# Gate logits formed as rows of tokens, and where the first expert's first hidden sums stand

## The chip, the cores and the metric

The kernel runs on one core of a Trainium2 chip. The metric is the device time of one execution in microseconds (us); lower is better. A core has TensorE (matmuls), VectorE, ScalarE and GpSimd (elementwise work), and SyncE, which issues the DMAs. In profiles they are PE (PEld is its weight load), DVE, ACT, POOL and SP.

## The reference

```python
x = attention(q, k, v, centroids)        # clustered mask, 1536 tokens x 512
h = x @ w_in                             # 512 -> 2048
g = (a0 + a1*h + a2*h**2 + a3*h**3) / (1 + |b0|*|h| + |b1|*h**2 + 1e-6)
x = g @ w_out                            # 2048 -> 512
logits = x @ w_gate                      # 512 -> 8
P = np.exp(logits - logits.max())        # 1536 x 8
for _ in range(8):
    P /= P.sum(1, keepdims=True) + 1e-9  # over experts
    P /= P.sum(0, keepdims=True) + 1e-9  # over tokens
    P *= N / E
out = 0
for e in range(8):
    out += P[:, e:e+1] * (np.maximum(x @ w1[e], 0) @ w2[e])
```

## The kernel before, in words

Everything is computed in float32 quality from pairs of rounded parts: a value is a high part (`...h`) and a low part (`...l`), and a product takes three matmuls (high with high, high with low, low with high). Activations lie transposed, features on the partitions and tokens on the free axis. Tokens come in four chunks of 384 (`HS`); a chunk holds three tiles of 128 tokens, so there are twelve tiles.

There are three stages. Attention comes first. The second is the rational MLP: for every chunk c and feature block f (16 of them), `hidden(c, f)` is twelve matmuls into PSUM bank f % 4, ScalarE and VectorE work out g, and `mlp_out(c, f)` is twelve matmuls that add g times `w_out` into banks 4 to 7. TensorE runs `hidden` four blocks ahead of `mlp_out`. For one block VectorE executes seven operations (`newton_a`, `quad`, `newton_b`, `numer_a`, `quotient`, `numer_b`, `g_low`); five of them read two tensors from SBUF and two read one operand from PSUM. `g_low(f)` waits for ScalarE's `g_hi(f)`, which waits for `mlp_out(f-2)` and for `quotient(f)`; `mlp_out(f)` waits for `g_low(f)`. VectorE counts the reads of a hidden block in `hid_read`.

The third stage is the mixture of eight experts. An expert has eight units s, each four quarters of hidden sums (`H`) and six output tiles (`Y`). The first expert uses plain sums: `plain_quarter(s, q)` is twelve matmuls of 384 tokens into bank q, ScalarE takes the ReLU (`hidden_hi`), VectorE the low part (`hidden_lo`), and a quarter's bank comes free when its low part is done. In the last four steps of the last MLP chunk, where no further `hidden` is left, TensorE issues the four quarters of unit 0. The order of the first expert is written out by hand: H1, H2, H3, Y0, Y1, H4, ... (`FIRST_PLAN`).

The gate logits before: `gate_tile(tt)` makes the x tile of 128 tokens the stationary operand and moves the 16 columns of `wgs` (high and low part of the eight gate columns) past it, eight matmuls with 16 columns each, accumulated in the free part of banks 4 and 5. Nine tiles are issued after `mlp_out(3, f)` for f = 3 to 11, the last three in a row after quarter 1 of unit 1 of the first expert. VectorE then adds the halves (`gate_start`), takes the maximum, GpSimd reduces it over partitions (`partition_all_reduce`), ScalarE takes the exponential (`gate_exp`), and eight rounds (`sinkhorn_round`) follow on VectorE, with one `partition_all_reduce` on GpSimd in each. A round stands after each `hidden_lo` from unit 1, quarter 2 on. The first output tile of the first expert waits for the gate.

Each engine runs its own list in order. GpSimd's around the change: `w1_part(0,0)` (from hidden block 9 of the last chunk on), `w2_part(0,0)`, `w1_part(0,1)` (after hidden block 15), then a wait for the whole MLP, `w2_part(0,1)`, the reduction of the maximum, the eight reductions of the rounds, `w1_part(0,2)` and so on. A `w1_part` is two `TENSOR_SCALAR` for the high part and two `TENSOR_TENSOR` (line 1402) for the low part; a `w2_part` is one of each. SyncE's list loads the raw weights of part j+1 once the low parts of part j are done.

## Time and profile before

| | us |
|---|---|
| median of 3 runs | 1548.17 |
| lowest, highest | 1546.44, 1548.43 |
| the profiled execution's own time | 1548.05 |
| its span | 1546.1 |
| PE busy | 1527.8 (99%) |
| DVE busy | 1050.3 (68%) |
| ACT busy | 582.6 (38%) |
| POOL busy | 556.8 (36%) |

The profile is one execution. Its span runs from the first to the last instruction; the execution's own time is 1.95 us more. Times of rows are counted from the span's start. Starts of pipelined matmuls lie closer together than their durations, so the cost of a matmul in a stream is read from the distance between starts. In the span the last MLP chunk ends at 546.94 us, and the rest is the eight experts.

### The profile page before, as it was taken

The numbers are of one execution on the slowest core, as the hardware profiler recorded it, in microseconds if no ns is written. First come the engines' busy times: TensorE is split into PE (matmuls) and PEld (weight loads), VectorE is DVE, ScalarE is ACT, GpSimd is POOL, SyncE is SP. The second block draws the span as 40 slices with busy tenths as digits, with TensorE's granted clock in tenths as the row PEclk, the third lists the DMA queues.
The fourth block names the chain that finished last, engine by engine and source line by source line (L and its number), as shares of the span: only waits on it lengthen the run. The fifth ranks groups of instructions, "written<-read, shape, count | busy, mean of one in ns | idle before, by whom it ended". The sixth has DMA issues, their size and how long they took to land.

```text
span 1546.1 us, 25017 instructions
## 1 busy us (share of the span) xinstructions
PE 1527.8 (99%) x8305; PEld 1418.9 (92%) x8305; DVE 1050.3 (68%) x1828; ACT 582.6 (38%) x1219; POOL 556.8 (36%) x402
## 2 busy tenths in 40 slices
PE   8999999999999999999999999999999999999999
PEld 8998889999999998999999989989999999999997
DVE  6888887999888855355656556656565656565655
ACT  6888888878777520221111111111111111111111
POOL 3455653010001114984253252442432434425320
PEclk9999999999999999999999999999999999999999
DMA  4776764100000101010110110101101101011002
GB/s 128 181 183 163 184 173 130 68 1 1 1 1 28 42 14 40 16 55 15 41 55 14 41 42 27 41 14 41 41 27 42 41 27 42 14 41 55 14 14 82
DMA packets 74722, 84.28 MB, mean 55 GB/s; under 512 B 6768, under 2 KB 53008, under 8 KB 74640
## 3 DMA queue, kind: packets, MB, share of 16 engines
q1 hardware_dynamic: 74640, 83.33, 19.2%
q8 instruction: 34, 0.56, 0.1%
q14 instruction: 48, 0.39, 0.1%
HBM read 54.65 MB, written 3.19 MB: 37 GB/s over the span
## 4 chain that ended last, share of the span: by engine, by line
PE 89%; DVE 3%; issue 2%; SPq 2%; ACT 2%; DMA 1%; POOL 1%; ACTq 0%; POOLq 0%; DVEq 0%
PE ps L789 11%; PE ps L790 11%; PE ps L791 11%; PE ps L680 9%; PE ps L679 9%; PE ps L678 9%; PE ps L715 3%; PE ps L716 3%; PE ps L717 3%; PE ps L633 3%; PE ps L635 3%; PE ps L634 3%; PE ps L606 2%; PE ps L590 2%; PE ps L547 1%
## 5 line engine op out<-in xcount | busy, mean ns | idle before, releaser
L1355 DVE SCALAR_TENSOR_TENSOR acc<-ps,gate,acc 128x512 f32<-128x512 f32 x372 | 278.9, 750 | 186.6 <-PE ps L791 186.6
L789 PE MATMUL ps<-w2h,hh 128*128 128x512 f32 x768 | 299.1, 389 | 0.7 <-DVE acc L1352 0.7
L791 PE MATMUL ps<-w2h,hl 128*128 128x512 f32 x768 | 299.0, 389 | 0.0
L790 PE MATMUL ps<-w2l,hh 128*128 128x512 f32 x768 | 299.0, 389 | 0.0
L1010 ACT ACTIVATE hh<-ps 128x384 fp32r<-128x384 f32 x256 | 119.7, 491 | 371.2 <-PE ps L680 210.5
L1318 DVE SCALAR_TENSOR_TENSOR hl<-ps,hh 128x384 fp32r<-128x384 f32 x256 | 141.4, 553 | 96.6 <-ACT hh L1010 90.5
L1048 ACT ACTIVATE p1s<-ps 128x384 f32<-128x384 f32 x56 | 27.6, 492 | 452.9 <-PE ps L680 452.9
L791 PEld LDWEIGHTS ps<-w2h,hl 128*128 128x128 f32 x768 | 144.2, 188 | 30.3
L789 PEld LDWEIGHTS ps<-w2h,hh 128*128 128x128 f32 x768 | 144.2, 188 | 29.1 <-DVE acc L1352 1.1
L790 PEld LDWEIGHTS ps<-w2l,hh 128*128 128x128 f32 x768 | 144.2, 188 | 28.0
L680 PE MATMUL ps<-XTh,w1l 128*128 128x384 f32 x448 | 150.7, 336 | 0.0
L1550 POOL TENSOR_SCALAR w1h<-raw 128x1792 fp32r<-128x1792 f32 x28 | 47.9, 1710 | 285.1 <-PE ps L680 284.7
L679 PE MATMUL ps<-XTl,w1h 128*128 128x384 f32 x448 | 149.9, 335 | 0.0
L678 PE MATMUL ps<-XTh,w1h 128*128 128x384 f32 x448 | 149.7, 334 | 0.0
L1402 POOL TENSOR_TENSOR w1l<-raw,w1h 128x1792 fp32r<-128x1792 f32 (+2 forms) x34 | 121.7, 3583 | 2.6
L680 PE MATMUL ps<-th,w1l 128*128 128x384 f32 x336 | 113.6, 338 | 0.0
L679 PE MATMUL ps<-tl,w1h 128*128 128x384 f32 x336 | 113.3, 337 | 0.0
L678 PE MATMUL ps<-th,w1h 128*128 128x384 f32 x336 | 112.7, 335 | 0.0
L1145 DVE TENSOR_TENSOR PTl<-ps,PTh 128x384 fp32r<-128x384 f32 x192 | 97.5, 549 | 15.4 <-ACT PTh L900 13.8
L1117 DVE TENSOR_REDUCE small<-ps 128x1 f32<-128x768 f32 x96 | 91.4, 953 | 14.3 <-PE ps L573 14.3
L1562 POOL TENSOR_SCALAR w2h<-raw 128x1024 fp32r<-128x1024 f32 x32 | 34.1, 1065 | 171.4 <-PE ps L791 138.2
L900 ACT ACTIVATE PTh<-ps 128x384 fp32r<-128x384 f32 x192 | 84.3, 486 | 27.6 <-PE ps L606 26.6
(173 smaller groups left out, 3412.7 us busy)
## 6 DMA issues: line engine op xcount, KB each, us to landing
raw<-in_w SPq DMA_DIRECT2D x64, 256.0 KB, 3.2
raw<-in_w SPq DMA_DIRECT2D x32, 512.0 KB, 3.6
K<-KH SPq DMA_DIRECT2D x30, 192.0 KB, 4.2
Q<-QH SPq DMA_DIRECT2D x30, 192.0 KB, 4.7
win_raw<-in_w_in SPq DMA_DIRECT2D x16, 256.0 KB, 3.8
Kraw<-in_kT SPq DMA_DIRECT2D x8, 384.0 KB, 3.1
Qraw<-in_qT SPq DMA_DIRECT2D x8, 384.0 KB, 4.3
vraw<-in_v SPq DMA_DIRECT2D x8, 384.0 KB, 3.2
```

The lines of the kernel that those rows point to most:

```text
L678: pe.matmul(o, ah, xh[:, k, :], start=(start and k == 0), stop=False, skip_group_check=True)
L679: pe.matmul(o, ah, xl[:, k, :], start=False, stop=False, skip_group_check=True)
L680: last = pe.matmul(o, al, xh[:, k, :], start=False, stop=(k == 1), skip_group_check=True)
L789: pe.matmul(o, lh, w2h[b][:, fh, :], start=(fh == 0), stop=False)
L790: pe.matmul(o, lh, w2l[b][:, fh, :], start=False, stop=False)
L791: last = pe.matmul(o, ll, w2h[b][:, fh, :], start=False, stop=(fh == 1))
L1010: act.activation(hh[hbuf(e, s)][:, fh, thalf, :], ps[:, bank, 0:HS], ACT.Relu).then_inc(h_hi, 1)
L1117: dve.tensor_reduce(nmx(b * QT + t), ps[:, 2 * (t % 2):2 * (t % 2) + 2, 0:HS], AX.XY, ALU.max, negate=True).then_inc(max_done, 1)
L1145: dve.tensor_tensor(PTl[sl], ps[:, 4 + a, 0:HS].rearrange("p (k q) -> p k q", k=3), PTh[sl].bitcast(F32), ALU.subtract).then_inc(pt_lo, 1)
L1318: dve.scalar_tensor_tensor(out=hl[hb][:, fh, thalf, :], in0=ps[:, q, 0:HS], scalar=0.0, in1=hh[hb][:, fh, thalf, :].bitcast(F32), op0=ALU.max,
L1355: dve.scalar_tensor_tensor(out=acc[:, tt, :], in0=y, scalar=g, in1=acc[:, tt, :], op0=ALU.mult, op1=ALU.add).then_inc(y_added, 1)
L1402: return pool.tensor_tensor(dst, x, hi.bitcast(F32), ALU.subtract)
```

## The change

The stationary and the moving operand of the gate product change places. `gate_rows(c)` makes the 16 gate columns stationary and moves a chunk's 384 tokens past them: eight matmuls of 384 columns into 16 partitions of a bank of its own (banks 0, 1, 2 and 5). ScalarE copies each 16 x 384 result to SBUF (`gate_copy`), and `gate_transposes` turns it back in twelve transposes of 16 x 128 into bank 4, from which `gate_start` reads as before. The first three chunks' rows take the place of quarters 0 to 2 of unit 0 in steps f = 12, 13 and 14 of the last MLP chunk; quarter 0 moves to f = 15, and quarters 1 to 3, the last chunk's rows and the transposes stand between the MLP and H1. All rounds of the gate now stand ahead of a `hidden_lo`, from unit 1, quarter 0 on. `w2_part(0,1)` gets tiles of its own (`w2h_e`, `w2l_e`) and loses its wait for the end of the MLP.

```diff
--- before.py
+++ after.py
@@ -82,10 +82,10 @@
             return got, start
 
 
-        (XTh, XTl, ab, babs, wgf, wgs), o_win = pack(
+        (XTh, XTl, ab, babs, wgf, wgs, id16), o_win = pack(
             0, ("XTh", [P, B, DT, S], F32R), ("XTl", [P, B, DT, S], F32R),
             ("ab", [P, 4], F32), ("babs", [P, 3], F32), ("wgf", [P, DT, E], F32),
-            ("wgs", [P, DT, 2 * E], F32R))
+            ("wgs", [P, DT, 2 * E], F32R), ("id16", [P, 2 * E], F32))
         (winh, winl), o_free = pack(o_win, ("winh", [P, FT, DT, P], F32R), ("winl", [P, FT, DT, P], F32R))
 
 
@@ -160,6 +160,10 @@
         (w1h_e, _, w1l_e), _ = pack(
             o_win + 19456, ("w1h_e", [P, 4, 2, P], F32R), ("w1_gap", [P, 5120 // 4], F32), ("w1l_e", [P, 4, 2, P], F32R))
         (hh3, hl3), _ = pack(o_free, ("hh3", [P, 2, 2, HS], F32R), ("hl3", [P, 2, 2, HS], F32R))
+        (w2h_e,), _ = pack(o_win + 23552, ("w2h_e", [P, 2, DM], F32R))
+        (w2l_e,), _ = pack(o_win + 32768, ("w2l_e", [P, 2, DM], F32R))
+        (gate_ra,), _ = pack(o_win + 4096, ("gate_ra", [P, 2, HS], F32))
+        (gate_rb,), _ = pack(o_win + 50176, ("gate_rb", [P, 2, HS], F32))
         w1h, w1l, w2h, w2l = (w1h0, w1h1), (w1l0, w1l1), (w2h0, w2h1), (w2l0, w2l1)
         hh, hl = (hh0, hh1, hh2, hh3), (hl0, hl1, hl2, hl3)
         th, tl = (th0, th1), (tl0, tl1)
...
@@ -317,9 +322,21 @@
                 return FIRST_FREE[s] * YU
             return ((e * NU + s) - 1) * YU
 
-        def gate_logit(tt):
-
-            return ps[:, 4 + tt // QT, HS + (tt % QT) * 2 * E:HS + (tt % QT + 1) * 2 * E]
+        GATE_BANK = (0, 1, 2, 5)
+
+        def gate_row(c):
+
+            return (gate_ra, gate_rb)[c // 2][0:2 * E, c % 2, :]
+
+        def plain_bank(s, q):
+
+            return (q + 3) % 4 if s == 0 else q
+
+        def w2_of(e, j):
+
+            if isinstance(e, int) and e == 0 and j == 1:
+                return w2h_e, w2l_e
+            return w2h[j % 2], w2l[j % 2]
 
         def w1_free(e, j):
 
@@ -416,6 +433,7 @@
             load_v(0)
             sp.dma_start(ab[:], a_d).then_inc(const_in, 16)
             sp.dma_start(bwork[:, 0:2], b_d).then_inc(const_in, 16)
+            sp.dma_start(id16[0:2 * E, :], ident_d[0:2 * E, 0:2 * E]).then_inc(const_in, 16)
             sp.dma_start(wgf[:], w_gate.rearrange("(k p) e -> p k e", p=P)).then_inc(const_in, 16)
             def pair_loads(m, nxt):
 
@@ -643,10 +661,15 @@
                 if q == 0:
                     pe.wait_ge(w1_lo, j + 1)
                 wh, wl = (w1h_e, w1l_e) if j == 1 else (w1h[b], w1l[b])
-                if s == 0:
-                    pe.wait_ge(hid_read, (NCH - 1) * FT + 12 + q + 1)
-                at_least(pe, h_lo, 4 * (s - 1) + q + 1)
-                o = ps[:, q, 0:HS]
+                if s == 0 and q == 0:
+                    pe.wait_ge(hid_read, NCH * FT)
+                elif s == 0:
+                    pe.wait_ge(gate_copied, q)
+                elif s == 1:
+                    pe.wait_ge(h_lo, min(q + 2, 4))
+                else:
+                    pe.wait_ge(h_lo, 4 * (s - 1) + q + 1)
+                o = ps[:, plain_bank(s, q), 0:HS]
                 for kh in range(2):
                     slot = ((A11, A12), (S1, A22))[fh][kh] - 1
                     for k in range(2):
@@ -717,17 +740,31 @@
                     last = pe.matmul(o, woutl(f)[:, ds_], gh[:, f % 2, :], start=False, stop=(f == FT - 1))
                 last.then_inc(mlp_done, 1)
 
-            def gate_tile(tt):
-
-                b, ts = tt // QT, slice((tt % QT) * P, (tt % QT + 1) * P)
-                if tt == 0:
+            def gate_rows(c):
+
+                if c == 0:
                     pe.wait_ge(wg_ready, 2)
-                pe.wait_ge(x2_lo, (tt // CT + 1) * DT)
-
+                if c < NCH - 1:
+                    pe.wait_ge(hid_read, (NCH - 1) * FT + 12 + c + 1)
+                    pe.wait_ge(x2_lo, (c + 1) * DT)
+                else:
+                    pe.wait_ge(x2_lo, c * DT + 2)
                 for k in range(DT):
+                    if c == NCH - 1 and k >= 2:
+                        pe.wait_ge(x2_lo, c * DT + k + 1)
                     for m, xt_ in enumerate((XTh, XTl)):
-                        last = pe.matmul(gate_logit(tt), xt_[:, b, k, ts], wgs[:, k, :], start=False,
-                                         stop=(k == DT - 1 and m == 1), skip_group_check=True)
+                        last = pe.matmul(ps[0:2 * E, GATE_BANK[c], 0:HS], wgs[:, k, :], x_chunk(xt_, c, k),
+                                         start=(k == 0 and m == 0), stop=(k == DT - 1 and m == 1))
+                last.then_inc(gate_rowed, 1)
+
+            def gate_transposes():
+
+                for tt in range(NT):
+                    c, i = tt // CT, tt % CT
+                    if i == 0:
+                        pe.wait_ge(gate_copied, c + 1)
+                    last = pe.transpose(ps[:, 4, tt * 2 * E:(tt + 1) * 2 * E], gate_row(c)[:, i * P:(i + 1) * P],
+                                        id16[0:2 * E, :])
                 last.then_inc(gate_logits, 1)
 
             def mlp_chunk(c, more):
@@ -739,11 +776,11 @@
                             pe.wait_ge(xt_hi, BH // 2)
                             pe.wait_ge(xt_lo, BH // 2)
                         hidden(c + 1, f + AHEAD - FT)
+                    elif f + AHEAD - FT < NCH - 1:
+                        gate_rows(f + AHEAD - FT)
                     else:
-                        plain_quarter(0, f + AHEAD - FT)
+                        plain_quarter(0, 0)
                     mlp_out(c, f)
-                    if not more and 3 <= f < 3 + NT - CT:
-                        gate_tile(f - 3)
 
             def first_hidden(t):
 
@@ -775,32 +812,35 @@
 
                 j, c = UNITS[s]
                 u = e * NU + s
-                b, hb = j % 2, hbuf(e, s)
+                hb = hbuf(e, s)
+                w2hi, w2lo = w2_of(e, j)
                 pe.wait_ge(h_lo, 4 * (u + 1))
                 pe.wait_ge(w2_lo, e * NJ + j + 1)
                 for i in range(YU):
                     at_least(pe, y_added, u * YU + i - 3)
                     if isinstance(e, int) and e == 0 and s == 0 and i == 0:
-                        pe.wait_ge(sk_step, 2)
+                        pe.wait_ge(sk_step, 1)
                     o = ps[:, 4 + (s * YU + i) % 4, :]
                     thalf, t = i // CT, i % CT
                     for fh in range(2):
                         lh, ll = (x[hb][:, fh, thalf, t * P:(t + 1) * P] for x in (hh, hl))
-                        pe.matmul(o, lh, w2h[b][:, fh, :], start=(fh == 0), stop=False)
-                        pe.matmul(o, lh, w2l[b][:, fh, :], start=False, stop=False)
-                        last = pe.matmul(o, ll, w2h[b][:, fh, :], start=False, stop=(fh == 1))
+                        pe.matmul(o, lh, w2hi[:, fh, :], start=(fh == 0), stop=False)
+                        pe.matmul(o, lh, w2lo[:, fh, :], start=False, stop=False)
+                        last = pe.matmul(o, ll, w2hi[:, fh, :], start=False, stop=(fh == 1))
                     last.then_inc(y_done, 1)
 
             def first_expert():
+                plain_quarter(0, 1)
+                gate_rows(NCH - 1)
+                plain_quarter(0, 2)
+                gate_transposes()
+                plain_quarter(0, 3)
                 for kind, s in expert_plan(0):
                     if kind == "Y":
                         expert_out(0, s)
                         continue
                     for q in range(4):
                         plain_quarter(s, q)
-                        if s == 1 and q == 1:
-                            for tt in range(NT - CT, NT):
-                                gate_tile(tt)
 
             def expert(e):
                 for kind, s in expert_plan(e):
@@ -1009,18 +1049,23 @@
                 fh, thalf = QUARTERS[q]
                 act.activation(hh[hbuf(e, s)][:, fh, thalf, :], ps[:, bank, 0:HS], ACT.Relu).then_inc(h_hi, 1)
 
-            def plain_hidden(s):
+            def plain_hidden(s, quarters):
 
                 at_least(act, y_done, hbuf_free(0, s))
-                for q in range(4):
+                for q in quarters:
                     act.wait_ge(plain_done, 4 * s + q + 1)
-                    hidden_hi(0, s, q, q)
-                    if s == 1 and q == 1:
-                        gate_exp()
+                    hidden_hi(0, s, q, plain_bank(s, q))
+
+            def gate_copy(c):
+
+                act.wait_ge(gate_rowed, c + 1)
+                act.activation(gate_row(c), ps[0:2 * E, GATE_BANK[c], 0:HS], ACT.Copy).then_inc(gate_copied, 1)
 
             def split_sums(c):
 
                 act.wait_ge(t_sum, 4 * c + 4)
+                if c == 0:
+                    act.wait_ge(y_done, 4 * YU)
                 act.activation(th[c][:, T1, :, :], xs[:, 0, :, :], ACT.Copy).then_inc(t_hi, 1)
                 act.activation(th[c][:, T4:T2 + 1, :, :], xs[:, 2:4, :, :], ACT.Copy).then_inc(t_hi, 1)
 
@@ -1030,10 +1075,16 @@
                 act.activation(xblock(XTh, c, 0, 1), xs[:, 1, :, :], ACT.Copy).then_inc(t_hi, 1)
 
             def first_expert():
-                plain_hidden(0)
+                for c in range(NCH - 1):
+                    gate_copy(c)
+                plain_hidden(0, (0,))
                 x2_hi_part(NCH - 1)
+                plain_hidden(0, (1,))
+                gate_copy(NCH - 1)
+                plain_hidden(0, (2, 3))
+                gate_exp()
                 for s in range(1, NU):
-                    plain_hidden(s)
+                    plain_hidden(s, range(4))
                     if s == 5:
                         split_sums(0)
                         split_t3(0)
...
@@ -1356,20 +1409,22 @@
                                          op0=ALU.mult, op1=ALU.add).then_inc(y_added, 1)
 
             def first_expert():
-                for q in range(4):
-                    hidden_lo(0, 0, q)
+                hidden_lo(0, 0, 0)
                 x2_lo_part(NCH - 1)
                 gate_pads()
+                hidden_lo(0, 0, 1)
+                hidden_lo(0, 0, 2)
+                gate_start()
+                hidden_lo(0, 0, 3)
+                gate_exponent()
                 r = 0
                 for kind, s in expert_plan(0):
                     if kind == "H":
                         for q in range(4):
-                            if s == 1 and q == 2:
-                                gate_start()
-                            hidden_lo(0, s, q)
-                            if (s, q) >= (1, 2) and r < SINK:
+                            if r < SINK:
                                 sinkhorn_round(r)
                                 r += 1
+                            hidden_lo(0, s, q)
                     else:
                         for i in range(YU):
                             add_output(0, s, i)
@@ -1554,14 +1609,14 @@
             def w2_part(e, j):
 
                 n = e * NJ + j
-                b = j % 2
                 pool.wait_ge(raw2_in, (n + 1) * 16)
                 if not (isinstance(e, int) and e == 0 and j < 2):
                     pool.wait_ge(y_done, w1_free(e, j) * YU)
                 carry_wait()
-                pool.tensor_scalar(w2h[b][:], raw2[:], 1.0, 0.0, ALU.mult, ALU.add).then_inc(w2_hi, 1)
+                hi, lo = w2_of(e, j)
+                pool.tensor_scalar(hi[:], raw2[:], 1.0, 0.0, ALU.mult, ALU.add).then_inc(w2_hi, 1)
                 pool.wait_ge(w2_hi, n + 1)
-                lo_part(w2l[b][:], raw2[:], w2h[b][:]).then_inc(w2_lo, 1)
+                lo_part(lo[:], raw2[:], hi[:]).then_inc(w2_lo, 1)
 
             def token_sums(c):
 
@@ -1594,7 +1649,6 @@
             w1_part(0, 0)
             w2_part(0, 0)
             w1_part(0, 1)
-            pool.wait_ge(mlp_done, NCH * FT)
             w2_part(0, 1)
 
             pool.wait_ge(sk_max, 1)
```

## Rows read from the trace of the kernel before

**Rows 1.** The page: TensorE's busy time (share, instructions), and the chain by engine.
```profile
PE 1527.8 (99%) x8305; PEld 1418.9 (92%) x8305; DVE 1050.3 (68%) x1828; ACT 582.6 (38%) x1219; POOL 556.8 (36%) x402
...
PE 89%; DVE 3%; issue 2%; SPq 2%; ACT 2%; DMA 1%; POOL 1%; ACTq 0%; POOLq 0%; DVEq 0%
```
**Rows 2.** Waits of TensorE: us in total, times, longest.
```profile
PE ps L789 <- DVE acc L1352: 0.7, 1, 0.7
```
**Rows 3.** Timeline of TensorE, last MLP chunk: start, duration, engine, line.
```profile
524.22 0.17 PE L729 MATMUL ps<-wgs,XTh 128*128 128x16 f32 x1
...
529.31 0.17 PE L729 MATMUL ps<-wgs,XTh 128*128 128x16 f32 x1
...
534.40 0.33 PE L655 MATMUL ps<-XTh,w1h 128*128 128x384 f32 x1
...
538.58 0.33 PE L655 MATMUL ps<-XTh,w1h 128*128 128x384 f32 x1
```
**Rows 4.** Timeline of TensorE, first expert from the last gate tiles to H4.
```profile
551.10 0.17 PE L729 MATMUL ps<-wgs,XTh 128*128 128x16 f32 x1
...
553.99 0.67 PE L655 MATMUL ps<-XTh,w1h_e 128*128 128x384 f32 x1
...
557.44 0.34 PE L655 MATMUL ps<-XTh,w1h_e 128*128 128x384 f32 x1
...
559.52 0.34 PE L655 MATMUL ps<-XTh,w1h 128*128 128x384 f32 x1
...
576.16 0.39 PE L789 MATMUL ps<-w2h,hh 128*128 128x512 f32 x1
...
592.81 0.39 PE L789 MATMUL ps<-w2h,hh 128*128 128x512 f32 x1
...
593.49 0.34 PE L655 MATMUL ps<-XTh,w1h 128*128 128x384 f32 x1
```
**Rows 5.** Windows of TensorE: stretch, length, busy (instructions), granted clock, DMA share, GB/s.
```profile
202.70:203.95 1.25, 1.25 (x13) 1.00 1.00 214
...
555.00:556.00 1.00, 1.00 (x4) 0.50 0.00 0
```
**Rows 6.** Timeline of TensorE in the attention stage: small matmuls and transposes.
```profile
202.70 1.42 PE L547 MATMUL ps<-cB,Kraw 128*128 x12
203.95 0.85 PE L606 MATMUL ps<-ident,Pb 128*128 128x128 f32 x6
```
**Rows 7.** Timeline of GpSimd, `w2_part(0,0)` in the last MLP chunk.
```profile
501.45 1.36 POOL L1562 TENSOR_SCALAR w2h<-raw 128x1024 fp32r<-128x1024 f32 x1
502.90 2.56 POOL L1402 TENSOR_TENSOR w2l<-raw,w2h 128x1024 fp32r<-128x1024 f32 x1
```
**Rows 8.** Timeline of VectorE beside it and two blocks later.
```profile
501.82 1.40 DVE L1159 SCALAR_TENSOR_TENSOR TB<-TA,babs,TB 128x384 f32<-128x384 f32 x1
503.14 2.73 DVE L1171 SCALAR_TENSOR_TENSOR TA<-TB,TA 128x384 f32<-128x384 f32 x1
...
507.45 0.56 DVE L1196 SCALAR_TENSOR_TENSOR gl<-TC,gh 128x384 fp32r<-128x384 f32 x1
...
511.06 0.56 DVE L1196 SCALAR_TENSOR_TENSOR gl<-TC,gh 128x384 fp32r<-128x384 f32 x1
```
**Rows 9.** Timeline of GpSimd, the maximum's reduction; in brackets the idle time before.
```profile
557.49 0.38 POOL L1601 PARTITION_ALL_REDUCE sk<-sk  x1 [6.63 <-issue]
```
**Rows 10.** Timeline of VectorE, the maximum and two rounds' distance.
```profile
554.54 0.25 DVE L1294 TENSOR_REDUCE sk<-sk 128x1 f32<-128x96 f32 x1
...
558.95 0.56 DVE L1318 SCALAR_TENSOR_TENSOR hl<-ps,hh 128x384 fp32r<-128x384 f32 x1 [0.89 <-ACT hh L1010]
...
561.71 0.56 DVE L1318 SCALAR_TENSOR_TENSOR hl<-ps,hh 128x384 fp32r<-128x384 f32 x1
```
**Rows 11.** Timeline of ScalarE, the exponential and a ReLU.
```profile
558.09 0.38 ACT L1003 ACTIVATE gate<-sk 128x96 f32<-128x96 f32 x1 [6.30 <-DVE sk L1296]
...
559.72 0.49 ACT L1010 ACTIVATE hh<-ps 128x384 fp32r<-128x384 f32 x1 [0.88 <-PE ps L657]
```

More of the change, by code:

```diff
@@ L221, in build @@
         gate_ready = sem("gate_ready")
+        gate_rowed, gate_copied = sem("gate_rowed"), sem("gate_copied")
         gate_logits = sem("gate_logits")
@@ L240, in build @@
         stored = sem("stored")
-        NCONST = 3
+        NCONST = 4
         ROWS = 16 * 8
@@ L1288, in gate_start, with gate_exponent @@
             def gate_start():
-                for half in range(2):
-                    dve.wait_ge(gate_logits, (half + 1) * QT)
-                    chain(dve.tensor_reduce(lg[:, :, half * QT:(half + 1) * QT].rearrange("p e t -> p t e"),
-                                            ps[:, 4 + half, HS:HS + QT * 2 * E].rearrange("p (t r e) -> p t e r", r=2, e=E),
-                                            AX.X, ALU.add))
+                dve.wait_ge(gate_logits, 1)
+                chain(dve.tensor_reduce(lg.rearrange("p e t -> p t e"),
+                                        ps[:, 4, 0:NT * 2 * E].rearrange("p (t r e) -> p t e r", r=2, e=E),
+                                        AX.X, ALU.add))
                 dve.tensor_reduce(pmax, sk[:, 0:E * NT], AX.X, ALU.max).then_inc(sk_max, 1)
+            def gate_exponent():
                 dve.wait_ge(sk_gmax, 1)
@@ L1317, in hidden_lo @@
                 dve.wait_ge(h_hi, (e * NU + s) * 4 + q + 1)
-                dve.scalar_tensor_tensor(out=hl[hb][:, fh, thalf, :], in0=ps[:, q, 0:HS], scalar=0.0,
+                bank = plain_bank(s, q) if isinstance(e, int) and e == 0 else q
+                dve.scalar_tensor_tensor(out=hl[hb][:, fh, thalf, :], in0=ps[:, bank, 0:HS], scalar=0.0,
                                          in1=hh[hb][:, fh, thalf, :].bitcast(F32), op0=ALU.max,
```

## The prediction

> **What bounds the kernel now.** I read the busy times and the chain first: TensorE is busy 99% of the span and carries 89% of the chain [rows 1]. So a matmul's slot removed from TensorE is worth its distance between starts, as long as nobody is late behind it. Then I read TensorE's waits. From the last MLP chunk on there is one, 0.7 us in Y0, for VectorE's first scaled output [rows 2]. Then the timelines around the gate tiles, engine by engine, since there the change moves work of four engines. After H4 I found no step that the change touches and that is not released by TensorE, so from H4 on I let everything shift as a block.
>
> **What goes.** A step with a gate tile is 5.09 us long (524.22 to 529.31), one without 4.18 (534.40 to 538.58) [rows 3], so a tile costs 0.91; nine tiles are 8.19. The last three tiles, 24 matmuls in a row, take 551.10 to 553.99, 2.89 us. The quarter behind them (twelve matmuls of 384 columns) takes 553.99 to 557.44, 3.45 us; the next one 557.44 to 559.52, 2.08 [rows 4]: 1.37 lost. The granted clock shows why: 0.50 there, TensorE's lower level of 1.2 GHz, after the run of small matmuls [rows 5]. Together 4.26. The stall in Y0: twelve output tiles from 576.16 to 593.49 are 17.33, and 24 triples of matmuls at 0.68 (592.81 to 593.49) would be 16.32, so 1.01 is lost [rows 4]. It goes, because the eight rounds now end ahead of hidden low parts that TensorE has yet to wait for, and only then come outputs. Sum of what goes: 8.19 + 4.26 + 1.01 = 13.46.
>
> **What comes on TensorE.** Thirty-two matmuls of 384 columns. The trace of before has none with 16 columns in the stationary operand; the nearest rows are those with 128, at 2.08 / 12 = 0.173 apart [rows 4]. The moving side is the same, and it sets the distance. 32 x 0.173 = 5.54. Bounds: from the 0.111 of a gate matmul with 16 moving columns (0.91 / 8 is 0.114), 3.6 in all, to twice the moving time, 11, if nothing overlapped; I take 5.54. Twelve transposes, 16 moving columns of float32 against a 16 x 128 stationary operand: small matmuls of the attention stage stand 1.25 / 12 = 0.104 apart [rows 6], gate matmuls 0.11; twelve at 0.11 and 0.09 of refill behind them are 1.42 (1.2 to 1.8). Added: 6.96. Net so far: 13.46 - 6.96 = 6.50 gained.
>
> **What the moved wait of GpSimd costs.** `w2_part(0,1)` used to run after the MLP, beside VectorE operations that read PSUM. Now it runs right behind `w1_part(0,1)`, inside the MLP's last steps. The same pair of parts, (0,0), already stands in the MLP, and there VectorE's two-input SBUF operations are held: started at 501.82 one ends 0.41 after GpSimd's 501.45 operation ends (502.81), the one started at 503.14 ends 505.87, 0.41 after GpSimd's 505.46 [rows 7, 8]. So one such operation gets through per GpSimd operation. After that `g_low(8)` starts at 507.45 and the next block's at 511.06, 3.61 later [rows 8]: VectorE's own pace. The old step of 5.09 let it catch up at once; the new one of 4.18 gives back only 0.57 per step.
> I count from the end of `mlp_out(3, f)`, where the old gate tile starts; for f = 5 that is 524.22 - 5 x 5.09 = 498.75 [rows 3]. `g_low(8)` starts 8.70 after it and ends at 9.26, while TensorE will want it after two steps and a `hidden`, 8.36 + 2.09 = 10.45: no stall.  But VectorE is then 3.7 us behind where it could be, and at f = 13, five steps on, still 0.9. There GpSimd's second pair starts, in the same phase. Let T be the end of `mlp_out(3,11)`. The six GpSimd operations, alternating with one VectorE operation each (0.3 per turn), end at about T - 0.6, 0.1, 2.2, 3.2, 4.5 and 7.3. The held operation of block 14 ends at 7.7, and the rest of its step with `g_low(14)` takes 3.2 more: T + 10.9. TensorE wants it at T + 1.39 + 2.09 + 1.39 + 2.09 + 1.39 = 8.35. Stall 2.55 there, and 0.1 for `g_low(13)` (done at 4.95, wanted at 4.86): 2.65. `g_low(15)`, at about T + 13.7, is wanted at T + 15.2: nothing. Quarter 0's wait for all hidden reads is met at T + 10.2, before the stall ends. Bounds: nothing, if VectorE is in phase and the stretch is covered, to 3.5, if one more operation is caught.
>
> **What the rounds cost.** Let E be the end of the MLP. Quarter 1, rows, quarter 2, transposes, quarter 3: E + 6.25 + 1.39 + 1.42 = 9.06. The rows of the last chunk want its low parts, which came 2.7 us after the MLP's end; TensorE reaches the last of them at 3.1. Then ReLU 0.20 later for 0.49, low part 0.56, bias and exponential about 0.55 [rows 11]: the first round starts at E + 10.85. A round with its low part is 561.71 - 558.95 = 2.76, less the first one's small delay 2.72 [rows 10]. The low part of unit 2, quarter 3, stands behind eight rounds: E + 32.7. TensorE wants that bank at E + 9.06 + 11 x 2.08 = 31.9. So H3 stalls by 0.9, in its last two quarters (0 to 2.5: an empty cover is worth 2.7 per round). GpSimd's 6.63 us of idleness before the maximum's reduction [rows 9] now begins at about T + 7.3 and lies under the MLP.
>
> **What I cost at nothing.** ScalarE's first three gate copies (some 0.5 each, like its 0.49 for 128 x 384 [rows 11]) come between `g_hi(15)` at about T + 13.1 and the ReLU of quarter 0, and TensorE reads their banks only after the MLP, at T + 17.2; without that cover they would cost 1.5. The fourth copy stands a quarter's length (2.08) ahead of the transposes. The new wait of ScalarE for Y3 before it splits the token sums stands behind unit 5's ReLUs, which the plan issues after Y3. Behind GpSimd's earlier `w2_part` SyncE issues the next raw w2 earlier; its user waits for Y2. The 16 x 16 identity is one small load at the kernel's start, ahead of the gate weights on SyncE's list, and it is read 500 us later. The Y0 wait for the gate counts one step fewer and is long met.
>
> **The sum.** 13.46 - 6.96 - 2.65 - 0.90 = 2.95 gained on the profiled execution's 1548.05: 1545.1. That execution lies 0.12 under the median of the runs, so the forecast stands for the median too.
>
> **The rivals.**
> *No hold in the MLP's tail.* If VectorE has caught up by f = 13, or the alternation is gentler there, the 2.65 stays out: 13.46 - 6.96 - 0.90 = 5.6, 1542.4. For it: all slacks but one are positive. Against it: rows 7 and 8, and no cover of 0.91 per step any more.
> *The clock falls behind the transposes.* The rise and fall of before hung on 24 small matmuls in 2.89 us; the new run is twelve in 1.4 us. If it falls all the same, 1.37 and some 0.2 in the run itself come back, in front of the first round: 2.95 - 1.55 = 1.4 gained, 1546.65. Against it: twelve small matmuls and six transposes in the attention stage (202.70 to 204.6) ran at granted clock 1.00 [rows 5, 6].
> The Trainium skill's page "TensorE: Matmul & The Clock Gate", Part 4, says that a transpose does not count as TensorE work in the way a matmul does, which speaks for a fall here. By it the time would be 1546.65; the attention rows do not bear it out for a run of this length.
> *GpSimd isn't ready for the maximum (the slower side).* The 6.63 us of idleness before the reduction lasted 2.7 beyond the maximum (554.54 + 0.25 to 557.49) [rows 9, 10]. If it begins when the maximum arrives and not when GpSimd's last tensor operation ends, the reduction ends at E + 8.0 + 6.63 + 0.38 = 15.0, the first round starts at 15.65 instead of 10.85, and all 4.8 is on the path: 1549.9. It turns the sign once the idleness starts later than E + 6.1 (6.1 + 6.63 + 0.38 + 0.65 is 2.95 beyond 10.85). Against it: before, it began at 550.86, when the low part of w2 ended, 3.7 before the maximum existed.
> *The rows do not stream like other matmuls.* A 16-column stationary operand with a full-length pass has no row here; at 0.25 apart they would cost 2.5 more, 1547.6.
>
> **How the numbers follow.** Forecast 0.48, no hold 0.20, clock 0.14, odd rows 0.08, GpSimd late 0.06, rest 0.04. The forecast's own spread is about 1 us either way, from the replay. The range reaches down to "no hold" and up to the odd rows. What can be told from no change is 0.2%, 3.1 us; the forecast lies on that edge. Half of its weight and all of "no hold" are faster, 0.45; the clock, the odd rows and the other half are within, 0.47; GpSimd late and some of the rest are slower, 0.08.
>
> **What the changed profile would show.** Steps of 4.18 from f = 3 on; 0.17 between row matmuls; a wait of TensorE for `gl` of 2 to 3 us at f = 13 or 14 and VectorE operations of 1 to 2.7 us beside `w2_e`; granted clock 1.0 from the MLP's end to H3; the reduction of the maximum within 0.2 us of it; a wait of H3's last quarters for `hl` of about 0.9; no wait in Y0. If TensorE shows no wait for `gl` I have misread the hold; if the first round starts later than 12 us after the MLP, a chain of the gate.

## The result and the profile after

The changed kernel takes 1543.99 us (median of 22 runs, 1541.71 to 1546.76), the kernel before on the same chip 1547.22 (22 runs, 1545.45 to 1550.67); the ratio is 0.9979, 95% interval 0.9972 to 0.9986. That is 3.2 us faster, interval 2.2 to 4.3; forecast was 1545.1 and a gain of 2.95. Measured again later, the changed kernel came out at 0.9980 (0.9968 to 0.9992).

The profiled execution of the changed kernel has a span of 1539.8 and an own time of 1541.78, 6.3 less than that of before. Half of this lies ahead of anything that the change works on. Four landmarks on TensorE show it: the first matmul of the MLP, the end of the MLP (E, the first matmul of the quarter behind it), the start of H4, and the last matmul. The first two fences are timelines of TensorE (start, duration, engine, line), of the kernel before and of the changed one, at these landmarks; E + 51.00 in the second is the H4 row.

```profile
258.61 0.33 PE L633 MATMUL ps<-XTh,winh 128*128 128x384 f32 x1
...
546.94 0.33 PE L655 MATMUL ps<-XTh,w1h_e 128*128 128x384 f32 x1
...
1542.49 0.39 PE L791 MATMUL ps<-w2h,hl 128*128 128x512 f32 x1
```

```profile
255.44 0.33 PE L651 MATMUL ps<-XTh,winh 128*128 128x384 f32 x1
...
535.02 0.33 PE L678 MATMUL ps<-XTh,w1h 128*128 128x384 f32 x1
...
569.66 0.39 PE L827 MATMUL ps<-w2h,hh 128*128 128x512 f32 x1
...
586.02 0.33 PE L678 MATMUL ps<-XTh,w1h 128*128 128x384 f32 x1
...
1536.20 0.39 PE L829 MATMUL ps<-w2h,hl 128*128 128x512 f32 x1
```

With the H4 row of before [rows 4], the stretches are:

| stretch, us | before | after | difference |
|---|---|---|---|
| start to the MLP's first matmul | 258.61 | 255.44 | -3.17 |
| MLP | 288.33 | 279.58 | -8.75 |
| E to H4 | 46.55 | 51.00 | +4.45 |
| H4 to the last matmul | 949.00 | 950.18 | +1.18 |

The first line is the attention stage. The change adds one small load there and shifts tiles by 64 bytes, and nothing else; the stage scatters from 255.4 to 261.0 over the thirteen traces of this case, and from 255.4 to 259.2 over the two of the changed kernel alone. Whether the change has a small part in it these traces don't show. So all that follows goes by stretches that start behind it. The other three sum to -3.12, which agrees with the medians.

What TensorE waits for now (us in total, times, longest). The Y0 wait of [rows 2] is gone, and two of the forecast ones are there:

```profile
PE ps L738 <- DVE gl L1247: 3.8, 2, 2.3
...
PE ps L678 <- DVE hl L1371: 0.3, 1, 0.3
```

1.5 of the 3.8 is a wait that before has too, at the start of a chunk. The new one is here, in TensorE's timeline (in brackets the idle time ahead and what ended it), with the row matmuls ahead of it 0.17 apart:

```profile
521.21 0.34 PE L756 MATMUL ps<-XTh,wgs 128*16 128x384 f32 x1
521.38 0.34 PE L756 MATMUL ps<-XTl,wgs 128*16 128x384 f32 x1
...
525.05 0.44 PE L738 MATMUL ps<-gh,wouth 128*128 128x384 f32 x1 [2.29 <-DVE gl L1247]
```

GpSimd and VectorE at that place, one fence each (start, duration, engine, line; `gl` is the output of `g_low`). Read them side by side: VectorE's operation from 517.84 lasts 2.19 instead of its usual 0.6, the one from 519.95 1.09, and `gl`, started at 522.95, ends at 525.00, 0.43 after GpSimd's 522.03 + 2.54.

```profile
516.00 0.84 POOL L1586 TENSOR_SCALAR w1h_e<-raw 128x768 fp32r<-128x768 f32 x1 [16.25 <-PE ps L653]
...
517.59 3.04 POOL L1457 TENSOR_TENSOR w1l_e<-raw,w1h_e 128x768 fp32r<-128x768 f32 x2
520.60 1.36 POOL L1617 TENSOR_SCALAR w2h_e<-raw 128x1024 fp32r<-128x1024 f32 x1
522.03 2.54 POOL L1457 TENSOR_TENSOR w2l_e<-raw,w2h_e 128x1024 fp32r<-128x1024 f32 x1
542.55 0.38 POOL L1655 PARTITION_ALL_REDUCE sk<-sk  x1 [17.97 <-DVE sk L1344]
```

```profile
517.84 2.19 DVE L1210 SCALAR_TENSOR_TENSOR TB<-TA,babs,TB 128x384 f32<-128x384 f32 x1
519.95 1.09 DVE L1222 SCALAR_TENSOR_TENSOR TA<-TB,TA 128x384 f32<-128x384 f32 x1
...
522.95 2.05 DVE L1247 SCALAR_TENSOR_TENSOR gl<-TC,gh 128x384 fp32r<-128x384 f32 x1
...
542.16 0.26 DVE L1344 TENSOR_REDUCE sk<-sk 128x1 f32<-128x96 f32 x1
...
545.49 0.35 DVE L1353 TENSOR_REDUCE sk<-gate 128x12 f32<-128x108 f32 x1 [0.44 <-ACT gate L1043]
```

The last two rows are the maximum, which its reduction on GpSimd follows at 542.55 without delay, and the first round, at E + 10.47. The transposes stand before both: 12 in 0.84 us (540.67 to 541.51), begun 0.10 later than a matmul would have been, and the matmul behind them takes 0.29 until the next start where 0.17 is usual, so 1.05 in all. The clock column of the windows (length, busy and instructions of each engine, then granted clock, DMA share, GB/s) stays at 1.00 through them and behind them:

```profile
540.40 0.34 PE L680 MATMUL ps<-XTh,w1l 128*128 128x384 f32 x1
540.67 0.54 PE L766 MATMUL ps<-id,gate_ra 16*128 16x16 f32 x6
541.06 0.52 PE L766 MATMUL ps<-id,gate_rb 16*128 16x16 f32 x6
541.51 0.45 PE L678 MATMUL ps<-XTh,w1h 128*128 128x384 f32 x1
541.80 0.34 PE L679 MATMUL ps<-XTl,w1h 128*128 128x384 f32 x1
```

```profile
540.60:541.60 1.00, 1.00 (x14) 0.91 (x13) 0.30 (x1) 0.49 (x1) 0.00 (x0) 1.00 0.00 0
541.60:546.00 4.40, 4.40 (x26) 4.40 (x27) 1.87 (x7) 0.89 (x3) 0.38 (x1) 1.00 0.00 0
```

### The profile page after: what moved, and what is told of

Same layout as the page of the kernel before. It is cut to its first block, busy times and chain, and to the rows that moved or that the text cites. A ratio compares the mean times of both kernels' runs of the same rounds, so it can differ in the third digit from the quotient of the medians.

```text
span 1539.8 us, 24918 instructions
## 1 busy us (share of the span) xinstructions
PE 1520.5 (99%) x8253; PEld 1406.7 (91%) x8253; DVE 1054.4 (68%) x1827; ACT 583.9 (38%) x1223; POOL 556.9 (36%) x402
## 4 chain that ended last, share of the span: by engine, by line
PE 88%; DVE 5%; issue 3%; ACT 2%; SPq 1%; DMA 1%; POOL 0%; ACTq 0%; POOLq 0%; DVEq 0%
PE ps L828 11%; PE ps L829 11%; PE ps L827 11%; PE ps L703 9%; PE ps L701 9%; PE ps L702 9%; PE ps L624 3%; PE ps L738 3%; PE ps L740 3%; PE ps L653 3%; PE ps L739 3%; PE ps L651 3%; PE ps L652 3%; PE ps L608 2%; PE ps L565 1%
## 5 line engine op out<-in xcount | busy, mean ns | idle before, releaser
L829 PE MATMUL ps<-w2h,hl 128*128 128x512 f32 x744 | 290.5, 390 | 0.0
L828 PE MATMUL ps<-w2l,hh 128*128 128x512 f32 x744 | 290.4, 390 | 0.0
L827 PE MATMUL ps<-w2h,hh 128*128 128x512 f32 x744 | 289.4, 389 | 0.0
L829 PEld LDWEIGHTS ps<-w2h,hl 128*128 128x128 f32 x744 | 139.6, 188 | 29.2
L828 PEld LDWEIGHTS ps<-w2l,hh 128*128 128x128 f32 x744 | 139.6, 188 | 28.1
L827 PEld LDWEIGHTS ps<-w2h,hh 128*128 128x128 f32 x744 | 139.7, 188 | 27.8
L624 PE MATMUL ps<-ident,Pb 128*128 128x128 f32 x576 | 84.3, 279 | 8.6 <-DVE PTl L1196 8.6
```

Source lines behind the costliest of these rows:

```text
L624: last = pe.transpose(ps[:, 4 + a, k * P:(k + 1) * P], Pb[:, t1 % 2, a, k * P:(k + 1) * P], ident[:])
L827: pe.matmul(o, lh, w2hi[:, fh, :], start=(fh == 0), stop=False)
L828: pe.matmul(o, lh, w2lo[:, fh, :], start=False, stop=False)
L829: last = pe.matmul(o, ll, w2hi[:, fh, :], start=False, stop=(fh == 1))
```

## The experiments

All ratios are to the kernel before, on the same chip and in the same session; brackets hold 95% intervals. E, H4 and the stretches are as in the table.

**The kernel before, once more, and with its tiles moved.** The second edit does one small part of the change alone: the 64-byte tile at the head of the memory plan moves every tile behind it. It is never used.

```
-        (XTh, XTl, ab, babs, wgf, wgs), o_win = pack(
+        (XTh, XTl, ab, babs, wgf, wgs, id16), o_win = pack(
...
+            ("wgs", [P, DT, 2 * E], F32R), ("id16", [P, 2 * E], F32))
```

> The kernel before once more, as a control. The two profiled executions (before 1546.1 us of span, after 1539.8) differ by 6.3 us, the medians by 3.2. My theory: the 3 us too many are not of the change but of the attention stage, where the first matmul of the MLP starts at 258.61 us before and at 255.44 after. Then this run shows the MLP's first matmul anywhere between 255 and 260, and the stretch from it to the end of the MLP again 288.3 and from there to H4 46.55, within 0.3. Rival: the change moved the attention stage (it adds one DMA and shifts tiles by 64 bytes). Then this run starts its MLP at 258 to 259 again.

> The kernel before with nothing but the new 64-byte tile id16 in the first pack, so that every tile behind it lies 64 bytes further on, as after the change. In the MLP a step without gate tile is 4.18 us before and 4.16 after; over 64 steps this is 1.1 us that my sum did not have (first MLP matmul to MLP end: 288.33 to 279.58, 8.75 gained, 7.65 forecast). If the place of the tiles makes it, this run has steps of 4.16 and that stretch is 287.2; the attention stage may move too. If it comes with the execution or with other parts of the change, the steps stay at 4.18 and the stretch at 288.3.

Measured: the repeat 0.9995 [0.9984, 1.0005], its stretches 288.32, 46.58 and 948.99, within 0.03 of before: the stretches are exact to a few hundredths, where whole executions are not. The moved tiles: 0.9990 [0.9980, 1.0001], MLP 286.97 (a step of 24 matmuls takes 4.16 instead of 4.18), H4 to the end 950.19. So -1.36 and +1.19 of the table's differences belong to the place of the tiles and not to the gate. Against this kernel the change is worth -7.39 in the MLP and +4.45 between E and H4.

A by-product: in this execution the clock did not fall behind the 24 gate matmuls. These are its windows over the stretch that answers to [rows 5] and its wait that answers to [rows 2]:

```profile
550.00:552.00 2.00, 2.00 (x18) 2.00 (x18) 0.56 (x4) 0.00 (x0) 0.00 (x0) 1.00 0.67 244
...
554.00:556.00 2.00, 2.00 (x13) 2.00 (x12) 0.15 (x1) 0.18 (x1) 0.38 (x1) 1.00 0.00 0
```

```profile
PE ps L789 <- DVE acc L1352: 1.4, 1, 1.4
PE ps L655 <- DVE hl L1318: 0.3, 1, 0.3
```

and still E to H4 was 46.55. The 24 gate matmuls and the quarter behind them took 4.76 us, 1.59 less than before; TensorE gave 0.83 of it back in H3, where it now waits for `hl` (0.3 of that is idle time, the rest late starts behind it), reached Y0 0.75 earlier than before and lost that in Y0. So the stretch of before was set by the gate's chain on GpSimd and VectorE, and the clock's fall beside it cost nothing by itself.

**The second w2 pair of GpSimd held back**, first until the MLP's end (the wait that the change removed), then until VectorE's last `g_low`:

```
             w1_part(0, 1)
+            pool.wait_ge(mlp_done, NCH * FT)     # or: pool.wait_ge(g_lo, NCH * FT)
             w2_part(0, 1)
```

> The changed kernel with one part undone: the second w2 part on GpSimd waits for the end of the MLP again (it keeps its own tiles). Theory (GpSimd's operations hold VectorE's two-input ones): TensorE's wait for gl at f = 13, 2.46 us in the changed kernel, shrinks to 0.5 to 0.8, since the pair of w1 is still there, so the MLP ends 1.7 to 2.0 earlier; but GpSimd's 6.6 us of idleness before the maximum's reduction then begins 3.9 after the MLP's end and ends at 10.5 instead of before 7.5, the first round starts about 0.5 to 0.8 later after the MLP, and the stretch MLP end to H4 grows from 51.0 to 51.7. Net 1.1 us faster than the changed kernel. Rival (VectorE is late at f = 13 by its own pace and the first pair alone): the wait stays above 2 us and the kernel gets slower by the later round, 0.7.

> As the run before, but the second w2 part waits for the last g_lo of the MLP, 3 to 4 us ahead of its end, where VectorE has no two-input SBUF operation left. Theory: the wait for gl at f = 13 shrinks to 0.5 to 0.8 as well, and the idleness of 6.6 us before the reduction ends at about 6.6 after the MLP's end, ahead of the maximum (7.4), so the first round keeps its distance: MLP end to H4 stays 51.0. Net 1.8 us faster than the changed kernel (1542.2 against 1544.0 in the medians), 5.0 faster than before. Rival: as above, wait above 2 us, no gain.

Measured with the wait for the MLP: 0.9964 [0.9952, 0.9975]. The wait for `gl` at f = 13 is 0.48 (of the changed kernel the expectation gives 2.46, by how late the step is; its idle time is 2.29). MLP 277.72, so 1.86 less than after; E to H4 52.31, 1.31 more. GpSimd's timeline tells why:

```profile
533.70 1.06 POOL L1617 TENSOR_SCALAR w2h_e<-raw 128x1024 fp32r<-128x1024 f32 x1 [12.96 <-PE ps L740]
534.84 2.40 POOL L1457 TENSOR_TENSOR w2l_e<-raw,w2h_e 128x1024 fp32r<-128x1024 f32 x1
544.12 0.38 POOL L1656 PARTITION_ALL_REDUCE sk<-sk  x1 [6.88 <-issue]
```

The maximum was ready at 540.70 in that execution, and its reduction began 3.4 later, 6.88 after the last tensor operation; the first round started at E + 11.82 instead of E + 10.47, later than the 0.5 to 0.8 expected, and its 1.35 came out as four waits of TensorE for `hl` (1.2 together) in place of one of 0.3.

Measured with the wait for `g_low`: 0.9957 [0.9943, 0.9970]. MLP 277.80, E to H4 50.96, all of the 1.78 kept: the w2 parts end at 537.25 and the reduction at 544.59 is released by the maximum, 7.34 later:

```profile
533.72 1.05 POOL L1617 TENSOR_SCALAR w2h_e<-raw 128x1024 fp32r<-128x1024 f32 x1 [9.25 <-DVE gl L1247]
534.86 2.39 POOL L1457 TENSOR_TENSOR w2l_e<-raw,w2h_e 128x1024 fp32r<-128x1024 f32 x1
544.59 0.38 POOL L1656 PARTITION_ALL_REDUCE sk<-sk  x1 [7.34 <-DVE sk L1344]
```

Left at f = 13 is a wait of 0.48. So the hold by the second pair was worth 1.8. The ratios differ by more, 0.9979 to 0.9957 or 3.4 us; the clock falls that are told further down could be part of it, but no run shows that.

**Both w2 parts behind the last `g_low`**, to see where the 0.48 and the rest come from:

```
             w1_part(0, 0)
-            w2_part(0, 0)
             w1_part(0, 1)
+            pool.wait_ge(g_lo, NCH * FT)
+            w2_part(0, 0)
             w2_part(0, 1)
```

> The changed kernel with both w2 parts of the first expert behind the last g_low, so that only the two w1 parts stand in the MLP. Theory (the wait of TensorE at f = 13 is made of two parts: the lag of 3.7 us that the first pair of w1 and w2 leaves on VectorE, and the hold by the second w2): MLP stretch 277.1, no wait for gl at f = 13. Rival (only the second pair counts, the first lag is long made good): 277.7, as where the second w2 alone is held back. For the first expert both expect a loss: two w2 parts with a load of raw w2 between them end near E + 8, and the reduction of the maximum follows some 6.7 us behind them, near E + 14.7 instead of E + 10: E to H4 near 55.9, so that the whole is 1 to 4 us slower than the changed kernel.

Measured: 0.9987 [0.9977, 0.9997]. MLP 276.86, no wait for `gl` there at all: 2.72 less than after, of which the second pair alone gave 1.78 and the lag of the first pair 0.94 more. The prediction had VectorE "at f = 13, five steps on, still 0.9" behind, which is the same size; that it is the same 0.9 is not shown, since the prediction let only 0.1 of it reach TensorE. The first expert lost what was expected in kind but not in size: E to H4 54.06, not 55.9, since the parts ended 2 us sooner than I had reckoned. The gap behind them is the same again:

```profile
537.46 1.06 POOL L1617 TENSOR_SCALAR w2h_e<-raw 128x1024 fp32r<-128x1024 f32 x1 [3.80 <-DMA raw<-in_w]
538.61 2.40 POOL L1457 TENSOR_TENSOR w2l_e<-raw,w2h_e 128x1024 fp32r<-128x1024 f32 x1
547.61 0.38 POOL L1656 PARTITION_ALL_REDUCE sk<-sk  x1 [6.60 <-issue]
```

**The exponential and the first round ahead of the last low part of H0.**

```
                 gate_start()
+                gate_exponent()
+                sinkhorn_round(0)
                 hidden_lo(0, 0, 3)
-                gate_exponent()
-                r = 0
+                r = 1
```

(ScalarE's exponential goes ahead of the ReLU of quarter 3 likewise.)

> The changed kernel with the exponential and the first of the eight rounds ahead of the ReLU and the low part of unit 0, quarter 3. In the changed kernel the maximum is reduced at 542.93 us, but VectorE and ScalarE first take quarter 3's ReLU and low part, and the first round starts at 545.49, 10.47 us after the MLP's end; H3 stalls 0.99. Theory (rounds and TensorE race for the same bank): the first round starts about 8.7 after the MLP's end, the low part of unit 2, quarter 3, is ready before TensorE wants its bank, the stall goes, and MLP end to H4 is 50.0 instead of 51.0; MLP end unchanged (279.6 from the first MLP matmul). Rival: something else paces H3 (ScalarE's ReLU, the bank rotation), then 51.0 stays.

Measured: 0.9984 [0.9974, 0.9994], with MLP 279.54 and E to H4 51.14. The first round started 1.9 earlier, at E + 8.54, and nothing came of it. The loop still puts one round ahead of each low part, so that now every low part from H1 quarter 0 to H2 quarter 2 has one round more in front of it; the low part of H2 quarter 2 even started 0.8 later than after. The wait only moved, into two:

```profile
564.68 0.44 PE L678 MATMUL ps<-XTh,w1h_e 128*128 128x384 f32 x1 [0.18 <-DVE hl L1372]
567.39 0.45 PE L678 MATMUL ps<-XTh,w1h_e 128*128 128x384 f32 x1 [0.36 <-DVE hl L1372]
```

**Put together.** The first kernel joins the early exponential and the wait for `g_low`. The second also keeps the experts' tiles at the addresses of before, while the MLP's stay moved by 64 bytes. The third also leaves out the round that stood between the two low parts:

```
-                            if r < SINK:
+                            if r < SINK and (s, q) != (1, 0):
                                 sinkhorn_round(r)
```

> Both edits together: the second w2 part waits for the last g_lo, and the exponential and first round stand early. Theory: first MLP matmul to MLP end 277.8 as with the first edit, MLP end to H4 50.0; 2.8 us faster than the changed kernel, 5.7 faster than before (about 1541.5 against 1547.2). Rival: the earlier maximum now meets GpSimd's idleness (ends 6.6 after the MLP's end, the maximum comes at 7.4), and the gain is only the first edit's 1.8.

> As e_best, but the tiles of the experts stay where they lay before the change, and only those of attention and MLP lie 64 bytes further; id16 lies behind everything. With the 64-byte pad alone the MLP's step was 4.16 instead of 4.18 (1.35 us in all) and the experts took 1.2 us more (H4 to the last matmul: 950.2 against 949.0). Theory (the place of the operands in SBUF sets 0.02 us per step of 24 matmuls): the MLP keeps 277.8 and H4 to the last matmul returns to 949.0, so 1.2 us faster than e_best. Rival (the experts' loss comes from instruction order or DMA, or from XTh, which hasn't moved): H4 to the end stays 950.2.

> Built on the run with the experts' tiles in their old places, the second w2 pair held for the last g_low, and the exponential and the first round ahead of the last low part of H0. New: no round stands between the last low part of H0 and the first one of H1, so rounds two to eight stand ahead of the low parts of H1 quarters 1 to 3 and of H2 quarters 0 to 3. Theory (the stall in H3 comes from VectorE's order: each low part waits behind one round too many): from the first round at E + 8.5 the low part of H2 quarter 3 starts near E + 8.5 + 8 x 2.72 = E + 30.3, ahead of the E + 31.9 at which TensorE wants it; no wait for hl in H3, E to H4 50.0 instead of 51.1. MLP stretch 277.8, H4 to the last matmul 949.0; in all some 3.8 faster than the changed kernel, 1540.2. Rival (the ends of the rounds depend on something else than where they stand): E to H4 stays at 51.1, and the time is that of the run it is built on.

| us | MLP | E to H4 | H4 to the last matmul | ratio |
|---|---|---|---|---|
| after | 279.58 | 51.00 | 950.18 | 0.9979 [0.9972, 0.9986] |
| first | 277.81 | 51.11 | 950.19 | 0.9960 [0.9946, 0.9973] |
| second | 277.75 | 51.09 | 948.99 | 0.9957 [0.9944, 0.9971] |
| third | 277.78 | 49.97 | 948.99 | 0.9951 [0.9937, 0.9964] |

Of the first kernel 50.0 between E and H4 was expected; it came out at 51.11, since the early exponential did nothing here either. The gains add up in the stretches: 1.8 from the wait, 1.19 from the place of the experts' tiles, and 1.12 from the order of the rounds, less the 0.1 that the early exponential costs where the order stays as it was. The order of the rounds was forecast to 0.03: TensorE has no wait for `hl` left between E and H4. Without the early exponential it was not tried. The third, at 1540.39 (6 runs, against 1547.87 of before), beats both kernels: 4.0 us below the changed one by the three stretches, 5.6 by the medians of one session and 3.6 by those of two.

**Four times the transposes**, for the clock:

```
-                    last = pe.transpose(...)
+                    for _ in range(4):
+                        last = pe.transpose(...)
```

> The changed kernel with each of the twelve transposes issued four times, 48 in a row. In the changed kernel the twelve took 0.94 us (0.078 each) at granted clock 1.00. This is my clock rival at a longer run: before the change 24 gate matmuls in 2.7 to 2.9 us brought the lower clock in two of three executions. Theory 1 (small work counts as little, transposes or not): in 3.7 us the clock falls to 0.50 in or behind the run, and the stretch from the transposes' start to H1 is 2.8 longer by the transposes and 1 to 3 more by the clock. Theory 2 (transposes keep the clock like other work): clock 1.00 throughout, 2.8 longer.

Measured: 0.9998 [0.9986, 1.0010]. E to H4 53.88, 2.88 more than after. The 48 transposes stand 0.064 apart; the timeline and the windows behind them (TensorE alone: length, busy and instructions, granted clock, DMA share, GB/s):

```profile
545.66 1.66 PE L767 MATMUL ps<-id,gate_ra 16*128 16x16 f32 x24
547.18 1.64 PE L767 MATMUL ps<-id,gate_rb 16*128 16x16 f32 x24
548.74 0.44 PE L678 MATMUL ps<-XTh,w1h 128*128 128x384 f32 x1
```

```profile
548.70:550.00 1.30, 1.30 (x9) 1.00 0.00 0
550.00:554.00 4.00, 4.00 (x16) 0.57 0.02 4
554.00:556.00 2.00, 2.00 (x14) 1.00 0.00 0
```

The run takes 3.08 instead of 0.84, 2.24 more; the two quarters behind it take 5.86 instead of 4.27, 1.59 more; and 0.93 of the late starts in H3 is gone, which leaves 2.9. So behind the longer run the clock did fall to its lower level of 1.2 GHz (0.57 is the mean of a stretch with some of both levels; from 550.2 to 553.6 it is 0.50), in the one trace that there is. With 12 transposes, in 0.84 us, it stayed at 1.00 behind them in all nine traces. So the rival's mechanism exists, and the change's twelve did not set it off.

**The changed kernel, traced again.**

> The changed kernel once more, unchanged, for a second trace. Expected: E to H4 51.0, H4 to the last matmul 950.2, the wait for gl at f = 13 2.3 us. The MLP stretch tells two things apart: 279.6 again if the wait leaves the granted clock alone; 281 if the clock falls behind it, as it did in the run with 48 transposes.

Measured: 0.9980 [0.9968, 0.9992]. E to H4 50.99, H4 to the end 950.19, the wait at f = 13 2.28. But the MLP took 281.04, 1.46 more than in the first trace, with this behind the wait at 528.81:

```profile
530.00:536.00 6.00, 6.00 (x27) 4.93 (x27) 4.51 (x9) 3.09 (x7) 0.00 (x0) 0.73 0.22 81
```

where the first trace has 1.00. The run with 48 transposes, whose MLP is the same, shows 0.74 and 280.95 there; the one with the early exponential 1.00 and 279.54. So of four traces with this same wait, two had a clock fall that cost 1.4 us behind it. The five traces that have 0.48 in its place all lie between 277.72 and 277.81 in the MLP, and the one without any wait has no fall there either. That speaks for the wait as the cause, which then does not bring the fall every time; two of four against none of six is not enough to show it.

## Why the prediction held, step by step

**Nine gate tiles, and rows in their place.** Against the kernel with only its tiles moved, the MLP is 7.39 shorter. Forecast from the same terms: 8.19 of tiles and 6.24 for three quarters (2.08 each) moved behind E, less 4.15 for 24 row matmuls at 0.173 and the 2.65 of waiting: 7.63. Most of the difference is the gate tile: with the tiles moved a step with one takes 5.05 and one without 4.16, so nine are worth 8.01. The rows stream as assumed, 0.173 apart with 16 stationary columns; that rival is out.

**GpSimd's hold.** Right in kind and in size; the wait came one block earlier than said: 2.29 of idle time at f = 13 and nothing at f = 14, where I had 0.1 and 2.55. My replay let an operation of block 14 be the one that is caught by the long `w2l` operation; it was `g_low(13)` itself. In the replay it starts 4.39 after the end of `mlp_out(3,11)`; in the trace that end is at 517.73 and `g_low(13)` starts 5.22 behind it, inside the operation that started 4.30 behind it. What the wait cost is more than its idle time, since starts behind it are late too: the MLP with both w2 parts held back is 2.72 shorter, against 2.65 forecast, of which 1.8 is the second pair and 0.9 the first. What the step missed is the clock: behind the wait of 2.3 us it fell in two of four traces and took 1.4 more, and the forecast had the clock's fall only behind the gate matmuls and transposes. How often the untraced runs pay it they cannot say.

**Three tiles, the clock, the Y0 wait.** 4.26 + 1.01 goes, and the stretch E to H4 comes out at 51.00 against a forecast of 46.55 + 6.25 + 1.39 + 1.42 - 4.26 - 1.01 + 0.90 = 51.24. But my reason was wrong in one place: I took the clock's 1.37 and the Y0 wait's 1.01 as two independent losses. The moved-tiles kernel shows that they are one: without the fall, H3 and Y0 wait the longer. The sum was right only because both went together, which is luck of the change and not of the reasoning. Had the change removed the fall alone, the prediction would have promised 1.37 and got none.

**Transposes.** 1.42 forecast, 1.05 measured: the starts are 0.065 apart (six in 540.67 to 541.06), closer than the 0.104 and 0.114 of the nearest rows [rows 3, 6]. The clock stayed up. The Trainium skill's "TensorE: Matmul & The Clock Gate", Part 4, says that transposes do not count as TensorE work as matmuls do; the run with 48 agrees, by the 0.57 behind them, but the 24 gate matmuls of before brought the clock down too, so it does not tell transposes from other small matmuls; with twelve no trace shows a fall.

**The rounds.** First round at E + 10.47 against 10.85, nearly all from the shorter transposes; 2.72 per round and low part; 0.99 lost in H3 (quarters 1 to 3 take 7.23 instead of 6.24) against 0.90. "GpSimd late" did not happen: its reduction follows the maximum at once, because 17.97 us lie between it and the last tensor operation. Its condition was real, though. Where the maximum was ready sooner, the reduction came 6.60 to 6.88 after GpSimd's last tensor operation. In the changed kernel some 11 us of cover are left over; with the wait for `g_low`, 7.34 lie between the two and only half a microsecond is left. The Trainium skill's "GPSIMD Engine Reference", section 2.1, gives some 6 us, with no instruction to be seen, for the first call of a freshly loaded kernel on GpSimd; the traces agree with the size within a microsecond, and that this is the cause here was not tested.

**What was priced at nothing** and wasn't is the 64-byte identity. It moves every tile behind it, which gave 1.36 in the MLP and took 1.19 in the experts. I had looked at its load and not at its address. The two nearly cancel: 0.17 is left as a gain. The gate's own part, against the kernel with moved tiles, is 7.39 - 4.45 = 2.94, where the sum had 2.95; together 3.12. That the parts meet so closely is in part luck: the misses go both ways (0.4 of shorter transposes for it; 0.2 for the gate tiles and 0.1 each for the waiting and for H3 against it). And the medians, whose interval goes from 2.2 to 4.3, say no more than that the gain is near the forecast.

Of the experts' 1.2, 0.2 lies between H4 and the first matmul of the second expert and 1.0 behind it. Which tile's address does it was not tried and stays open.

## What to carry to other kernels

Two losses that stand one behind the other on the critical engine may be one loss with two faces: before adding their prices, ask whether the second would grow if the first went. When a helper engine's work is moved for another's sake, look which operations of the engines beside it are drawn out while it runs: here a wait for the last `g_low` still let the work end with the MLP (at 537.25, with E at 537.06), and gave back the 1.8 that a start two steps sooner cost. And if rounds are interleaved with other work, moving the first one earlier gains nothing while the order behind it is unchanged; take out the round that stands in front of the work that is waited for.

## What the runs showed of the hardware

- The same 24 matmuls of 384 columns take 4.16 or 4.18 us, depending on a shift of their operands by 64 bytes; the stretch of the experts takes 949.0 or 950.2, and there the shifted place is the slower one. Both are steady to 0.02 over all traces.
- Small float32 transposes (16 x 128 in, 16 columns moving) stand 0.065 us apart in a run of 12 and 0.064 in a run of 48; 24 gate matmuls with 16 moving columns stand 0.11 apart (2.59 us for 24 where the clock stays at 1.00). Matmuls of 384 moving columns stand 0.173 apart with 16 stationary columns as with 128.
- In the last MLP chunk, each VectorE operation of the MLP with two inputs in SBUF that begins while a GpSimd tensor operation runs ends 0.40 to 0.43 after it ([rows 7, 8] and the pair of fences above). It is not so everywhere: 67 us into the MLP of the changed kernel a `gl` operation from 322.93 takes its usual 0.56 although GpSimd's from 322.50 lasts 2.73, and all thirteen traces have this one.
- The granted clock fell to 0.50 after a wait of 2.3 us in two of four traces, after 24 small matmuls in two of three, and after 48 transposes in the only trace with them; each fall made TensorE's matmuls take 1.4 to 1.6 us more.
- GpSimd started the first reduction across partitions 6.60 to 6.88 us after its last tensor operation in the five traces where its operand was ready by then (6.60 to 6.64 in four of them) [rows 9]; reductions that follow each other have no such gap.
